# Expert weights loaded by SyncE with the expert in a register, split without strides, and FFN weights loaded earlier

### What is the reference?

```python
def _moe_ref(x, w_skip, w_gate, w1, w2):
    skip_score = x @ w_skip
    do_compute = skip_score > 0
    out = x.copy()
    xc = x[do_compute]
    logits = xc @ w_gate
    e_idx = np.argmax(logits, axis=1)
    logits_s = logits - logits.max(-1, keepdims=True)
    probs = np.exp(logits_s)
    probs /= probs.sum(-1, keepdims=True) + 1e-09
    gate_w = probs[np.arange(len(xc)), e_idx]
    for e in range(E):
        mask = e_idx == e
        h = np.maximum(xc[mask] @ w1[e], 0.0)
        y[mask] = gate_w[mask, None] * (h @ w2[e])
    out[do_compute] = xc + y
    return out

def _moe2_ref(x, w1, w2, w3, w_out):
    h = np.maximum(np.maximum(x @ w1, x @ w2), x @ w3)
    return h @ w_out

def reference(**kwargs):
    attn_out = _attn_ref(**attn_kwargs)      # 4 batches, 8 heads, 768 positions, 48 wide
    x = attn_out.transpose(0, 2, 1, 3).reshape(B * S, H * D)      # 3072 tokens x 384
    x = _moe_ref(x=x, **moe_kwargs)          # 8 experts, 384 -> 1024 -> 384
    return _moe2_ref(x=x, **moe2_kwargs)     # 384 -> 768 -> 384
```

### Which lines change?

SyncE reads a tile's expert into a register from a list of integers and loads w1 in three pieces of 128 rows, one for each third of the depth, and w2 in one DMA; GpSimd keeps the gathers of x and the scatter. w1 is laid out as its pieces are used, so that its splits run over contiguous columns, each with its own semaphore step. The low part of w1 is written over the raw w1, and its high part has two buffers, the second over the memory of the lists. The transposes of x read contiguous columns. The FFN's weights are loaded by SyncE between the attention's last steps, once the attention's buffers under them are free; v's token buffers have moved to leave that memory.

```diff
--- before.py
+++ after.py
@@ -111,11 +111,12 @@
         half_pi = sb("half_pi", [P, 1])
 
         a_re_tok, a_im_tok = ([arena.take([HH, D]) for i in range(2)] for x in range(2))
-        q_tok, k_tok, v_tok = ([arena.take([HH, D]) for i in range(2)] for x in range(3))
+        q_tok, k_tok = ([arena.take([HH, D]) for i in range(2)] for x in range(2))
         square, side, length, log, root, left = (arena.take([HH, D]) for x in range(6))
         angle = length
         la = arena.take([HH, 2, D])
         turns = [arena.take([HH, D]) for i in range(2)]
+        v_tok = [arena.take([HH, D]) for i in range(2)]
         rotation = [arena.take([2, HH, D]) for i in range(2)]
         grow_q, grow_k = (arena.take([HH, D]) for x in range(2))
         grow_end = [arena.take([HH, D]) for i in range(2)]
@@ -179,25 +180,23 @@
         te_sum = arena.take([NT])
 
         arena.at = max(arena.at, KC * F_)
-        ew1_low = arena.rounded("expert_w1_low", [KC * F_], at=0)[:, :]
-        w_row = arena.take([NT], U32)
+        over_lists = arena.rounded("expert_w1_high1", [KC * F_], at=0)[:, :]
+        tile_expert = arena.take([NT], I32, parts=1)
         who = arena.take([EA * NT], U32)
         tiles_used = arena.take([1], I32, parts=1)
 
         fw, fw_low = zip(*(arena.split_in_place(f"ffn_w_low{i}", KC * F2) for i in range(4)))
         fw_high = [arena.rounded(f"ffn_w_high{i}", [KC * F2])[:, :] for i in range(4)]
         after_weights = arena.at
-        ew1 = [arena.take([KC * F_]) for i in range(2)]
+        ew1, ew1_low = zip(*(arena.split_in_place(f"expert_w1_low{i}", KC * F_) for i in range(2)))
         ew2, ew2_low = zip(*(arena.split_in_place(f"expert_w2_low{i}", FJ * DM) for i in range(2)))
-        ew1_high = arena.rounded("expert_w1_high", [KC * F_])[:, :]
+        ew1_high = [arena.rounded("expert_w1_high0", [KC * F_])[:, :], over_lists]
         ew2_high = arena.rounded("expert_w2_high", [FJ * DM])[:, :]
         ex_x = [[arena.take([DM + 1]) for a in range(EA)] for i in range(2)]
         ex_xt = [[arena.rounded(f"expert_xt{i}_{part}", [KC, ET]) for part in ("high", "low")] for i in range(2)]
         before_h = arena.at
         ex_h = [arena.rounded(f"expert_h_{part}", [FJ, ET]) for part in ("high", "low")]
         ex_z = [[arena.take([DM]) for a in range(EA)] for i in range(2)]
-        w1_rows = moe_w1.rearrange("e (p c) f -> (e p) (c f)", c=KC)
-        w2_rows = moe_w2.rearrange("e (p j) d -> (e p) (j d)", j=FJ)
         off = bass.IndirectOffsetOnAxis
         in_row = arena.rounded("who_in_row", [TILES, P], at=before_h)
         rank_bank = bank[0]
@@ -249,12 +248,12 @@
         x_transposed, x_high, x_low, w1_high_ready, w1_low_ready, w2_high_ready, w2_low_ready = (
             sem(f"expert_{x}") for x in ("x_transposed", "x_high", "x_low", "w1_high", "w1_low", "w2_high", "w2_low"))
         up_done, h_high, h_low, down_done, z_done = (sem(f"expert_{x}") for x in ("up_done", "h_high", "h_low", "down_done", "z_done"))
-        x_asked, f_w_in, f_w_high, f_w_low = sem("x_asked"), sem("ffn_w_in"), sem("ffn_w_high"), sem("ffn_w_low")
+        f_w_in, f_w_high, f_w_low = sem("ffn_w_in"), sem("ffn_w_high"), sem("ffn_w_low")
         f_x_in, f_out = ([sem(f"ffn_{x}{i}") for i in range(2)] for x in ("x_in", "out"))
         f_turned, f_xt_high, f_xt_low, f_h_high, f_h_low, f_m_ready, f_down_done, f_out_copied = (
             sem(f"ffn_{x}") for x in ("turned", "xt_high", "xt_low", "h_high", "h_low", "m_ready", "down_done", "out_copied"))
         f_up_done, f_taken = ([sem(f"ffn_{x}{i}") for i in range(3)] for x in ("up_done", "taken"))
-        HOT, TILES_COUNTED, SLOTS, IN_ROW, WHO_READY = 4, 23, 30, 37, 38
+        HOT, TILES_COUNTED, SLOTS, IN_ROW, WHO_READY = 4, 21, 28, 35, 36
 
         def flat(t):
             return t[:, :, :].rearrange("p a b -> p (a b)")
@@ -270,12 +269,6 @@
 
         def heads(bl):
             return slice(bl * H, (bl + 1) * H)
-
-        def by_unit(w):
-            return w.rearrange("p (c j m) -> p c j m", c=KC, j=FJ)
-
-        def by_column(w):
-            return w.rearrange("p (c m j) -> p c j m", c=KC, j=FJ)
 
         STEPS = range(N)
 
@@ -485,14 +478,13 @@
                 if t > 0:
                     pe.wait_ge(x_low, 2 * t)
                 for n, (c, a) in enumerate(pieces):
-                    xv = ex_x[i][a][:, 0:DM].rearrange("p (m c) -> p c m", c=KC)
-                    ins = pe.transpose(et_bank[n // 4][:, n % 4 * P:n % 4 * P + P], xv[:, c, :], ident[:, :])
+                    ins = pe.transpose(et_bank[n // 4][:, n % 4 * P:n % 4 * P + P], ex_x[i][a][:, c * P:(c + 1) * P], ident[:, :])
                     if n % 4 == 3 or n == len(pieces) - 1:
                         ins.then_inc(x_transposed, 1)
 
             def expert_up(t):
                 i = t % 2
-                w = [x.rearrange("p (c j m) -> p c j m", c=KC, j=FJ) for x in (ew1_high, ew1_low)]
+                w = [x.rearrange("p (c j m) -> p c j m", c=KC, j=FJ) for x in (ew1_high[i], ew1_low[i])]
                 pe.wait_ge(w1_low_ready, t + 1)
                 pe.wait_ge(x_low, 2 * (t + 1))
                 for b_ in range(FJ // 2):
@@ -806,12 +798,12 @@
                     take_queries(i, 0)
 
             def split_w1(t):
-                act.wait_ge(ex_w1_in[t % 2], 16 * (t // 2 + 1))
-                if t > 0:
-                    act.wait_ge(up_done, 4 * t)
+                act.wait_ge(ex_w1_in[t % 2], 16 * KC * (t // 2 + 1))
+                if t > 1:
+                    act.wait_ge(up_done, 4 * (t - 1))
                 for c in range(KC):
-                    ins = act.activation(by_unit(ew1_high)[:, c], by_column(ew1[t % 2])[:, c], ACT.Copy)
-                ins.then_inc(w1_high_ready, 1)
+                    cols = slice(c * F_, (c + 1) * F_)
+                    act.activation(ew1_high[t % 2][:, cols], ew1[t % 2][:, cols], ACT.Copy).then_inc(w1_high_ready, 1)
 
             def split_w2(t):
                 act.wait_ge(ex_w2_in[t % 2], 16 * (t // 2 + 1))
@@ -1195,40 +1187,36 @@
             vec.wait_ge(list_step, 18)
             vec.tensor_reduce(te_sum[:, :], te[:, :, :], AX_X, ALU.add).then_inc(list_step, 1)
             vec.wait_ge(list_step, 19)
-            vec.tensor_scalar(te_sum[:, :], te_sum[:, :], float(E - 1), float(P), ALU.min, ALU.mult).then_inc(list_step, 1)
-            vec.wait_ge(list_step, 20)
-            vec.tensor_scalar(te_sum[:, :], te_sum[:, :], part_f[:, 0:1], None, ALU.add).then_inc(list_step, 1)
+            vec.tensor_scalar(tile_expert[:, :], te_sum[0:1, :], float(E - 1), None, ALU.min).then_inc(list_step, 1)
             vec.tensor_copy(tiles_used[:, :], ends[0:1, E - 1:E]).then_inc(list_step, 1)
-            vec.wait_ge(list_step, 21)
-            vec.tensor_copy(w_row[:, :], te_sum[:, :]).then_inc(list_step, 1)
             vec.tensor_tensor(flat(all_before), flat(all_before), flat(per_tile), ALU.subtract).then_inc(list_step, 1)
-            vec.wait_ge(list_step, 24)
+            vec.wait_ge(list_step, 22)
...
@@ -1238,10 +1226,11 @@
             vec.tensor_scalar(who[:, :], bank[1][:, 0:KN], float(N_TOK), None, ALU.add).then_inc(list_step, 1)
 
             def split_w1(t):
-                vec.wait_ge(w1_high_ready, t + 1)
+                i = t % 2
                 for c in range(KC):
-                    ins = vec.tensor_tensor(by_unit(ew1_low)[:, c], by_column(ew1[t % 2])[:, c], by_unit(ew1_high)[:, c].bitcast(F32),
-                                            ALU.subtract)
+                    cols = slice(c * F_, (c + 1) * F_)
+                    vec.wait_ge(w1_high_ready, KC * t + c + 1)
+                    ins = vec.tensor_tensor(ew1_low[i][:, cols], ew1[i][:, cols], ew1_high[i][:, cols].bitcast(F32), ALU.subtract)
                 ins.then_inc(w1_low_ready, 1)
 
             def split_w2(t):
@@ -1404,18 +1393,6 @@
             for m in STEPS:
                 copy_decay(m)
 
-            def gather_w1(t):
-                if t > 1:
-                    pool.wait_ge(w1_low_ready, t - 1)
-                pool.indirect_dma_start(out=ew1[t % 2], out_offset=None, in_=w1_rows,
-                                        in_offset=off(ap=w_row[:, t:t + 1], axis=0)).then_inc(ex_w1_in[t % 2], 16)
-
-            def gather_w2(t):
-                if t > 1:
-                    pool.wait_ge(down_done, 2 * (t - 1))
-                pool.indirect_dma_start(out=ew2[t % 2], out_offset=None, in_=w2_rows,
-                                        in_offset=off(ap=w_row[:, t:t + 1], axis=0)).then_inc(ex_w2_in[t % 2], 16)
-
             def gather_x(t):
                 i = t % 2
                 pool.wait_ge(list_step, WHO_READY)
@@ -1435,10 +1412,6 @@
             used = pool.value_load(tiles_used[:, :], min_val=0, max_val=NT)
             pool.wait_ge(gated, 2 * N)
             pool.wait_ge(exp_done, N)
-            for t in range(2):
-                with pool.If(used > t):
-                    gather_w1(t)
-                    gather_w2(t)
```

(82 more changed lines are left out.)

### Where does the old version spend its time?

One profiled execution on the slowest core, in us unless ns is written; L12 is line 12 of the kernel. 1 busy time (PEld: TensorE's weight loads), 2 busy tenths in 40 slices (PEclk: granted clock), 3 DMA queues, 4 the chain that ended last, 5 costly groups with the idle time before them and its releaser, 6 DMA issues.

```text
span 1053.5 us, 21421 instructions
## 1 busy us (share of the span) xinstructions
PE 901.1 (86%) x9314; PEld 801.8 (76%) x9314; DVE 573.0 (54%) x744; ACT 499.0 (47%) x636; POOL 99.2 (9%) x103
## 2 busy tenths in 40 slices
PE   0579899999989999998287778886999999999998
PEld 0258888878878888887287777775788888888887
DVE  2588697857889778841646676551231313232221
ACT  3778767766786767521255654440221212122211
POOL 2000000000000000000215444431000000000000
PEclk9678788867886978875578988888899999999999
DMA  6131312440441341101774444402101010100000
GB/s 135 30 77 32 77 52 57 106 107 2 107 107 50 60 106 47 34 16 54 284 262 146 150 172 155 167 28 81 34 1 60 1 60 8 53 10 21 16 16 31
DMA packets 145573, 79.29 MB, mean 75 GB/s; under 512 B 127875, under 2 KB 140956, under 8 KB 143426
## 3 DMA queue, kind: packets, MB, share of 16 engines
q1 hardware_dynamic: 141122, 47.23, 17.9%
q0 software_dynamic: 4352, 30.63, 8.1%
HBM read 61.36 MB, written 17.32 MB: 75 GB/s over the span
## 4 chain that ended last, share of the span: by engine, by line
PE 77%; issue 7%; ACT 7%; DVE 6%; SPq 2%; DMA 1%; POOL 0%; POOLq 0%; DVEq 0%; ACTq 0%
PE bank L598 7%; PE scores L582 7%; PE sums_bank L582 7%; PE bank L582 7%; PE bank L392 6%; PE scores L505 5%; PE bank L338 5%; PE bank L391 4%; PE sums_bank L505 3%; PE bank L406 3%; ACT expert_w_high L813 3%; PE bank L429 3%; PE sums_bank L319 2%; PE bank L521 2%; DVE expert_w_low L1243 2%
## 5 line engine op out<-in xcount | busy, mean ns | idle before, releaser
L1024 DVE TENSOR_TENSOR arena<-arena 96x512 f32<-96x512 f32 (+1 forms) x96 | 98.4, 1083 | 7.2 <-ACT arena L715 3.4
L894 ACT ACTIVATE ffn_h_high<-arena 128x512 fp32r<-128x512 f32 x36 | 22.8, 632 | 154.3 <-DVE arena L1328 154.3
L392 PE MATMUL bank<-arena 128*128 128x48 f32 x384 | 92.8, 346 | 0.2 <-issue 0.2
L715 ACT ACTIVATE arena<-bank 96x512 f32<-96x512 f32 x96 | 54.0, 587 | 70.2 <-PE bank L338 69.9
L392 PEld LDWEIGHTS bank<-arena 128*128 128x128 f32 x384 | 79.7, 266 | 0.0
L391 PE MATMUL bank<-arena 96*128 96x48 f32 x320 | 78.5, 335 | 0.9 <-ACT arena L731 0.9
L338 PE MATMUL bank<-ident,arena 128*96 128x128 f32 x384 | 69.6, 334 | 9.4 <-DVE arena L989 8.7
L1243 DVE TENSOR_TENSOR expert_w_low<-arena,expert_w_high 128x1024 fp32r<-128x1024 f32 x24 | 48.3, 2068 | 40.8 <-ACT expert_w_high L813 40.0
L338 PEld LDWEIGHTS bank<-ident,arena 128*96 128x96 f32 x384 | 56.3, 166 | 18.2 <-DVE arena L989 10.3
L365 PE MATMUL scores<-arena 96*32 96x32 f32 x1536 | 59.2, 205 | 11.7 <-issue 8.0
L391 PEld LDWEIGHTS bank<-arena 96*128 96x128 f32 x320 | 66.9, 258 | 1.3 <-issue 1.2
(11 more groups left out here) (210 smaller groups left out, 2507.3 us busy)
## 6 DMA issues: line engine op xcount, KB each, us to landing
x_rows<-arena SPq DMA_DIRECT2D x24, 192.5 KB, 3.1
arena<-in_a_re SPq DMA_DIRECT2D x24, 192.0 KB, 3.9
arena<-in_a_im SPq DMA_DIRECT2D x24, 192.0 KB, 3.8
arena<-in_q SPq DMA_DIRECT2D x24, 192.0 KB, 3.6
arena<-in_k SPq DMA_DIRECT2D x24, 192.0 KB, 3.7
arena<-in_v SPq DMA_DIRECT2D x24, 192.0 KB, 3.7
x<-arena SPq DMA_DIRECT2D x24, 192.0 KB, 3.0
arena<-x SPq DMA_DIRECT2D x6, 768.0 KB, 5.2
```

Of the source, the lines that this page charges most:

```text
L392: ins = pe.matmul(y, a_mats[:, hh, :], v_tok[n % 2][:, hh, :], start=(c == 0), stop=True)
L1024: return vec.tensor_tensor(dst, src, factors[m % 2][0:2 * D, :, col:col + count].unsqueeze(3).to_broadcast([2 * D, HH, count, 16]), ALU.mult)
```

### How long did it take before?

| | |
|---|---|
| time, median of 3 runs | 1047.77 us (1045.17 to 1051.66) |
| the profiled execution: time, span | 1055.48 us, 1053.5 us |
| busy in the span: TensorE, weight loads, VectorE, ScalarE, GpSimd | 901.1, 801.8, 573.0, 499.0, 99.2 us |
| first up projection starts, last down projection ends | 531.9 us, 725.9 us |
| granted TensorE clock, 500 to 520 us | 0.50 |
| granted TensorE clock, 540 to 560, 580 to 600, 620 to 640 us | 0.88, 0.91, 0.83 |
| granted TensorE clock, 760 to 900 us (FFN) | 1.00 |
| DMA share, 500 to 520, 520 to 540, 540 to 560 us | 0.63, 0.85, 0.62 |
| GpSimd's indirect DMAs in the experts: w1 and w2, x, scatter | 16, 16, 16 |

### What did the forecast say?

Once w1's split waits go, TensorE's own work was to take 153 us in the expert stage, 41 less; late x gives back about 18 and freer DMA adds 2: 41 - 18 + 2, about 25 us gained, 1022 us, range 1004 to 1034.

### What happened to the run time?

New time over old: 0.9547, so faster.

The kernel took 999.4 us (median of 4 runs, 995.1 to 1008.8) against 1047.8 us before (4 runs, 1045.2 to 1051.7). The ratio is 0.9547, with a 95% interval of 0.9467 to 0.9628: 4.5% faster. The range of the prediction, 1004 to 1034 us, lies above it.

The account below looks back on a forecast made before the run.

Parts of the forecast that it names:

- the place: The change acts in the expert stage: eight tiles taking 194 us of the kernel's 1047.8 us.
- the main mechanism: Expert stage: w1 split by pieces is ready during the down projection, removing 4 to 5 us wait before each up projection.
- the sign: Whole kernel: chance 0.92 of faster by over 1%, 0.05 within 1%, 0.03 slower.
- the slow first half of the up projection: Expert stage: an up projection's first half took 6.37 us, its second 4.33 us; part of this slowness goes.
- strided against plain: w1's splits: ScalarE's strided high parts took 6.63 us; plain splits of 3072 columns take 2.76 us there, 3.34 us on VectorE.
- the 16 to 20 us given back to late gathers of x: Expert stage: x lands late, costing 2 to 4 us at six tiles plus slower matmuls, 16 to 20 us lost.
- The other half of the term: Second gather of x in the expert stage: its data lands 4.4 us after issue.
- 1 to 3 us at the first tile from freer DMA queues: First expert tile: early FFN weights and register loads free the DMA queues, gaining 1 to 3 us.
- The rival to slower: Expert stage: waits for x keep TensorE at half clock, stage about 220 us, kernel 1074 us; chance of slower 0.03.

### Why was the prediction right and where it was wrong?

**The main cause.** Between two up projections, ScalarE and VectorE split the next w1 into high and low parts. Before, this took 12.7 us one after the other, by strided operations (6.6 us, then 6.1 us), and x's low parts 1 us more; TensorE had only some 9 us of transposes and down projection to run meanwhile. It stood still for up to 5.2 us before each of seven up projections, 33.2 us in all, and then worked at a lower granted clock for a while (0.50 for 3.3 us and 0.86 for 3.0 us behind one wait of 4.7 us). With plain columns and VectorE a piece behind ScalarE, everything is ready after 5.5 us and both losses are gone. The expert stage went from 194.0 to 147.7 us. The new splits of w1 alone, with GpSimd's old loads, gave 150.0 us; SyncE's loads with the old splits 193.4 us. With the old strided operations but VectorE a piece behind ScalarE it was 160.5 us, and with plain ones in series, ready after 7.4 us, 147.9 us: it is the length of the chain against TensorE's other work that counts. The second buffer for w1's high parts has no part in this: before, too, ScalarE began the next w1 (543.99 us) right behind its last piece of hidden values (543.50 us), as after (530.09 behind 529.60 us).

**Right: the place, the main mechanism and the sign.** The forecast was that w1's split chain bounds the stage, that it would be ready about 5 us after the hidden values, and that the wait and the slow first half of the up projection would go. The size of this gain was put too low: TensorE's own work in eight tiles was taken as 153 us, 41 us less than before, and the stage measured 147.7 us with all waits in it, 46.3 us less. A tile takes 18.5 us and not 19. (The 24.7 us a tile forecast for the kernel before are a slip: 194.0 us over eight tiles are 24.3 us.) Of the 46.3 us gained, 31.4 are idle time of TensorE (34.7 to 3.3 us) and 14.9 are its busy time (159.3 to 144.4 us), the same matmuls at a granted clock of 0.98 instead of 0.89.

**Right in form: strided against plain.** ScalarE's strided w1 took 6.63 us and its plain one 2.94 us for the same 3072 columns; VectorE's 6.06 us and 3.50 us. The Trainium skill (Advanced Engine Details and Errata, SBUF Cachelines) says that accesses that each fall in another 16-byte line of SBUF pay a penalty. A stride of 8 float32 columns, 32 bytes, is such a case, and the trace agrees: a factor of 2.3 on ScalarE and 1.7 on VectorE.

**Wrong: the 16 to 20 us given back to late gathers of x.** The forecast had TensorE wait 2 to 4 us for x in each of six tiles; it waited 3.0 us in all. This term put the forecast at 1022 us; without it the sum is 1047.8 - 41 - 2 = 1005 us, already near the range's low end, and with the 46.3 us gained in the stage it is 1001.5 us, against 999.4 us measured. (Six waits of 2 to 4 us are 12 to 24 us by themselves, so 16 to 20 us was also narrower than its own parts.) I took a gather beside VectorE's plain splits to last up to 5.8 us, as one had in the kernel before, and so to land x 11 to 13 us after the down projection. But in the new order that neighbour is not there yet. VectorE's split of w2 needs ScalarE's high part of w2 first, which itself starts at the end of the down projection. Before, VectorE was held up by w1's splits, so the result that the gather waits for (until 558.68 us) and the split of w2 (from 558.61 us) came together, and the gather began at 559.45 us beside the split. Now the result comes at once, GpSimd has 2.9 us free, and both gathers begin in them, as its timeline in the kernel after shows (the down projection ended at 538.68 us, VectorE's split of w2 began at 541.57 us):

```profile
540.08 0.95 POOL L1402 DMA_INDIRECT arena<-x_rows,arena  x1 [24.42 <-DVE arena L1261]
541.33 0.95 POOL L1402 DMA_INDIRECT arena<-x_rows,arena  x1 [0.30 <-issue]
542.58 3.24 POOL L1408 DMA_INDIRECT x<-arena  x1 [0.30 <-issue]
546.12 2.15 POOL L1408 DMA_INDIRECT x<-arena  x1 [0.30 <-issue]
```

The runs with strided splits bear this out: with SyncE's loads and the old splits in series, the split of w2 began at 550.35 us and the gather at 551.17 us, and it took 5.80 us again; with the strided splits in pieces the order was 562.87 us, then 563.08 us, in the first tile, and 3.97 us. x landed 9.2 us after the down projection's end. TensorE waited 3.0 us for it in four tiles together, never over 0.9 us, and the clock stayed up. The interference that I counted on is there, but it fell on the scatters: 3.24 us beside VectorE's splits, against 0.98 us where VectorE is idle (646.27 us), and TensorE waits for none of them. The Trainium skill (SBUF — State Buffer, SBUF: two separate sides) says that GpSimd and VectorE share a port pair which the one that starts first holds for its whole instruction, for a VectorE operation with two inputs in SBUF only against a GpSimd operation that reads SBUF. The trace fits that on GpSimd's side: the gather of 541.33 us ran on undisturbed for 0.95 us although the split began at 541.57 us, and the one of 563.08 us, begun 0.2 us behind a split, took 3.97 us. On VectorE's side no delay is seen: the split beside the gather took 3.36 us, as did the one of 519.98 us with GpSimd idle. The other half of the term was off the other way: x landed 6.6 us after the second issue, and not 4.4 us. The first error was the larger one, so x came just in time.

**Wrong: 1 to 3 us at the first tile from freer DMA queues.** From the end of the attention to the first up projection it took 31.5 us before and 31.2 us after. The list of tokens and the gather of x set this stretch, and they were not touched. With GpSimd loading the weights and the FFN's weights late, the same stretch took 31.2 us too, in the kernel that had the new splits of w1 alone. So neither the early FFN weights nor SyncE's loads can be seen there; in the whole stage the loads are worth 2.3 us (150.0 against 147.7 us, one profile each).

**The rival to slower**, waits for x that keep TensorE at half its clock through every up projection, did not come: the waits were too short, and the granted clock over the stage was 0.98.

### What carries over to other kernels?

Between two projections that share their operand buffers, compare the whole chain of preparation (here two engines one behind the other) with the work that the matrix engine has meanwhile. Against the plain splits, strided ones in series cost 46 us here and strided ones in pieces 13 us, a part of which may be the w1 loads that this kernel sent beside the gathers of x. Below the length of the down projection no further shortening brought anything: plain splits ready after 7.4 us gave 147.9 us, and after 5.5 us 147.7 us. And when a row shows an operation slowed by a neighbour, find out what releases the neighbour in the new order before the delay is carried over: there it may hit an operation that nobody waits for.

### What did the runs show of the hardware?

An idle time of 4.7 us of TensorE, with a granted clock of 0.72 over it, was followed by 3.3 us at 0.50 and 3.0 us at 0.86, so that 36 matmuls took 6.4 us instead of 4.3 us: over the stage, the gain in slow matmuls was about half as large as the gain in waits (14.9 to 31.4 us). Waits of 0.9 us left the clock at full speed. In four programs with the same attention its end moved by 21 us from profile to profile (487 to 508 us), with granted clocks of 0.86 and 0.73 for the stretch of 300 to 350 us in the first and the last of them: a gain in one stage is read better from that stage than from two spans.
